# Reading the first batch's expert output back before the second's is stored, block by block

## The edit

The tiles of batch 0 (0 to 5) are loaded back once the half units that hold its tokens are stored; how many these are is computed with the plan, by one more matmul and six small VectorE operations. The tiles 0 to 2 get a place of their own, 3 to 5 lie behind the buffers of the units. Tiles 6 to 11 wait for all stores as before, and w_r is loaded after them. ScalarE weights tiles 0, 1, 2, 5, 7, 9, 11; VectorE 3, 4, 6, 8, 10. Only tiles 0 to 2 are turned ahead of block 0's k products; 3 to 5 are turned behind all eight of them, 6 to 9 behind the first tile's r and v products, 10 and 11 behind the second's. The low part of w_r is made on GpSimd, its high part on ScalarE within block 0's k products. The first pass of the loop over blocks is written out. Cut to its core:

```diff
-        (yT,) = lay(RAW, KEEP, ("yT", [P, KD, BLOCKS * (HB + 1)]))
+        EARLY_BACK = 3
+        (y_early, yT) = lay(RAW, KEEP, ("y_early", [P, EARLY_BACK, D]), ("yT", [P, KD, BLOCKS * (HB + 1)]))
         c_bufs = lay(TEMP, REST, *[(f"kk{i}", [P, HB]) for i in range(KK)], *[(f"mix{i}", [P, HB]) for i in range(KD)])
         kk, mix = c_bufs[0:KK], c_bufs[KK:]
-        ro_bufs = lay(KEEP, TEMP, *[(f"r_sb{i}", [P, D]) for i in range(3)], *[(f"o_sb{i}", [P, D]) for i in range(3)])
-        r_sb, o_sb = ro_bufs[0:3], ro_bufs[3:6]
-        WR_TILE = 8
-        (wr_raw,) = lay(TEMP - 4 * KD * D, TEMP, ("wr_raw", [P, 2, 2 * D]))
-        assert TEMP - 4 * KD * D >= KEEP + 4 * WR_TILE * D
+        UNIT_TILES = 8
+        r_sb = [y_early[:, i, :] for i in range(3)]
+        o_sb = [keep[:, UNIT_TILES + 1 + i, :] for i in range(3)]
+        BACK = TEMP + 4 * (KK + KD) * HB
+        wr_raw = [flat(keep[:, UNIT_TILES - 2:UNIT_TILES, :]), *lay(BACK, TEMP + 16384, ("wr_raw1", [P, 2 * D]))]
         wr_parts = [x.rearrange("p (c o) n -> p c (o n)", o=2) for x in (wrh, wrl)]
...
 
+        def y_tile(n):
+
+            if n < EARLY_BACK:
+                return y_early[:, n, :]
+            return keep[:, UNIT_TILES + n - EARLY_BACK if n < NC else n - NC, :]
+
         def yT_bank(n):
 
-            return n if n < 3 else 4 + n % 4
-
+            return (0, 1, 2, 7, 5, 6, 0, 1, 2, 3, 0, 1)[n]
+
+        weighted_by_act, weighted_by_dve = (0, 1, 2, 5, 7, 9, 11), (3, 4, 6, 8, 10)
+
+        def weighted(n):
+
+            if n in weighted_by_act:
+                return s["yw_act"], weighted_by_act.index(n) + 1
+            return s["yw_dve"], weighted_by_dve.index(n) + 1
 
...
-            sp.wait_ge(s["x_stored"], 16 * NT)
-            sp.dma_start(wr_raw.rearrange("p c (o n) -> p (c o) n", n=D), w_r.rearrange("(c p) n -> p c n", p=P)).then_inc(s["wr_in"], 16)
-
...
 
+            sp.wait_ge(s["half_plan_done"], 2)
+            first_batch = [sp.value_load(half_plan[0:1, a:a + 1], min_val=E - 1, max_val=UNITS_MAX) for a in range(2)]
             total = all_units(sp)
+            for a in range(2):
+                sp.wait_ge(y_out[a], first_batch[a] * 16 + 16)
+            raw_free(E - 1, 1)
+
+            def load_y(n):
+                sp.dma_start(y_tile(n), y_dram[n * P:(n + 1) * P, :]).then_inc(y_in[n], 16)
+
+            for n in range(NC):
+                load_y(n)
             for a in range(2):
                 sp.wait_ge(y_out[a], total * 16 + 16)
             sp.wait_ge(s["x_ps_done"], total * 2 + 2)
-            for n in range(NT):
-                if n == WR_TILE:
-                    sp.wait_ge(s["wrl_done"], 2)
-                sp.dma_start(keep[:, n, :], y_dram[n * P:(n + 1) * P, :]).then_inc(y_in[n], 16)
+            for n in range(NC, NT):
+                load_y(n)
+            for i in range(2):
+                sp.dma_start(by(wr_raw[i], 2), w_r[2 * i * P:2 * (i + 1) * P, :].rearrange("(c p) n -> p c n", p=P)).then_inc(s["wr_in"], 16)
 
...
             for a in range(2):
                 pool.wait_ge(x_in[a], total * 16 + 16)
+            for c in range(2):
+                pool.wait_ge(s["wrh_done"], c + 1)
+                pool.tensor_tensor(out=wr_parts[1][:, c, :], in0=wr_raw[c], in1=wr_parts[0][:, c, :].bitcast(F32),
+                                   op=ALU.subtract).then_inc(s["wrl_done"], 1)
 
...
             total = all_units(act)
-            act.wait_ge(s["wr_in"], 16)
             act.wait_ge(s["y_ps"], total * 2 + FIRST)
-            for c in range(2):
-                act.activation(wr_parts[0][:, c, :], wr_raw[:, c, :], ACT.Copy).then_inc(s["wrh_done"], 1)
+
+            def wr_high():
+
+                act.wait_ge(s["wr_in"], 32)
+                for c in range(2):
+                    act.activation(wr_parts[0][:, c, :], wr_raw[c], ACT.Copy).then_inc(s["wrh_done"], 1)
 
             def y_weighted(n):
                 act.wait_ge(y_in[n], 16)
-                act.activation(keep[:, n, :], keep[:, n, :], ACT.Copy, scale=num[:, n:n + 1]).then_inc(s["yw_act"], 1)
+                act.activation(y_tile(n), y_tile(n), ACT.Copy, scale=num[:, n:n + 1]).then_inc(s["yw_act"], 1)
 
...
             act.wait_ge(s["num_done"], 1)
-            y_weighted(1)
+            for n in range(3):
+                y_weighted(n)
+            act.wait_ge(s["part_l"], PARTS + E * CH)
             yT_copy(1)
-            y_weighted(3)
-            y_weighted(5)
             act.wait_ge(s["yT_dve"], 2)
             act.wait_ge(s["yT_act"], 1)
             act.wait_ge(s["edge_done"], 1)
             act.wait_ge(s["omu_done"], 1)
             mix_high(0, 0, 0, first=True)
+            mix_high(0, 1, 1)
+            kk_high(0, range(0, 4))
+            wr_high()
+            kk_high(0, range(4, KF))
+            y_weighted(5)
             yT_copy(3)
             yT_copy(5)
-            y_weighted(7)
-            y_weighted(9)
-            mix_high(0, 1, 1)
-            kk_high(0, range(0, 4))
+            sigmoid(0, 0)
+            for n in (7, 9, 11):
+                y_weighted(n)
+            act.wait_ge(s["yT_dve"], 3)
+            act.wait_ge(s["yT_act"], 3)
+            act.wait_ge(s["edge_done"], 2)
+            mix_high(1, 0, 2)
             yT_copy(7)
             yT_copy(9)
-            y_weighted(NT - 1)
-            kk_high(0, range(4, KF - 1))
-            yT_copy(NT - 1)
-            kk_high(0, [KF - 1])
+            sigmoid(0, 1)
+            yT_copy(11)
+            sigmoid(0, 2)
+            mix_high(1, 1, 3)
+            kk_high(1)
             act.wait_ge(s["yT_dve"], NT // 2)
             act.wait_ge(s["yT_act"], NT // 2)
-            act.wait_ge(s["edge_done"], 2)
-            with act.Fori(0, BLOCKS - 1) as blk:
+            act.wait_ge(s["edge_done"], 3)
+            with act.Fori(1, BLOCKS - 1) as blk:
...
             dve.tensor_scalar(slots[:, :], psS0[:, 0:COLS], behind[:, 0:1], None, ALU.add).then_inc(s["slots_done"], 1)
 
+            dve.tensor_scalar(halves[:, :], psK[0:1, 2 * E - 1:2 * E], float(P - 1), None, ALU.add).then_inc(s["half_plan_done"], 1)
             link(dve.tensor_scalar(cnti[:, :], psK[0:1, 0:E], float(PAIR - 1), None, ALU.add))
             link(dve.tensor_single_scalar(cnti[:, :], cnti[:, :], 8, ALU.arith_shift_right))
...
+
+            dve.wait_ge(s["half_plan_done"], 1)
+            link(dve.tensor_single_scalar(halves[:, :], halves[:, :], 7, ALU.arith_shift_right))
+            link(dve.scalar_tensor_tensor(out=halves[:, :], in0=tcum[:, E - 1:E], scalar=2.0, in1=halves[:, :], op0=ALU.mult, op1=ALU.add))
+            link(dve.tensor_scalar(half_plan[:, 0:1], halves[:, :], 1.0, None, ALU.add))
+            dve.tensor_single_scalar(half_plan[:, 0:1], half_plan[:, 0:1], 1, ALU.arith_shift_right)
+            link(dve.tensor_single_scalar(half_plan[:, 1:2], halves[:, :], 1, ALU.arith_shift_right))
+            dve.sem_inc(s["half_plan_done"], 1)
 
...
-            for c in range(2):
-                dve.wait_ge(s["wrh_done"], c + 1)
-                dve.tensor_tensor(wr_parts[1][:, c, :], wr_raw[:, c, :], wr_parts[0][:, c, :].bitcast(F32),
-                                  ALU.subtract).then_inc(s["wrl_done"], 1)
-
...
             dve.wait_ge(s["num_done"], 1)
-            y_weighted(0)
-            y_weighted(2)
             yT_copy(0)
             yT_copy(2)
-            y_weighted(4)
-            y_weighted(6)
             dve.wait_ge(s["yT_dve"], 2)
             dve.wait_ge(s["yT_act"], 1)
+            edge(1)
             mix_low(0, 0, 0)
+            mix_low(0, 1, 1)
+            kk_low(0)
+            y_weighted(3)
+            y_weighted(4)
             yT_copy(4)
+            dve.wait_ge(s["yT_dve"], 3)
+            dve.wait_ge(s["yT_act"], 3)
+            mix_low(1, 0, 2)
+            for n in (6, 8, 10):
+                y_weighted(n)
+            result(0, 0)
             yT_copy(6)
-            y_weighted(8)
-            y_weighted(10)
-            mix_low(0, 1, 1)
-            kk_low(0, range(0, 4))
             yT_copy(8)
+            result(0, 1)
             yT_copy(10)
-            kk_low(0, range(4, KF))
+            dve.wait_ge(s["yT_dve"], 5)
+            edge(BLOCKS // 2 + 1)
+            mix_low(1, 1, 3)
+            result(0, 2)
+            kk_low(1)
             dve.wait_ge(s["yT_dve"], NT // 2)
             dve.wait_ge(s["yT_act"], NT // 2)
-
-            for n in (1, BLOCKS // 2 + 1):
-                ins = dve.tensor_copy(yT[:, :, n * (HB + 1):n * (HB + 1) + 1], yT[:, :, n * (HB + 1) - 1:n * (HB + 1)])
-            ins.then_inc(s["edge_done"], 1)
-            with dve.Fori(0, BLOCKS - 1) as blk:
+            with dve.Fori(1, BLOCKS - 1) as blk:
                 mix_low(blk + 1, 0, blk * 2 + 2)
...
             pe.matmul(psQ[:, 0:E * NT], lhsT=ones[:, :], rhs=upto[:, :], start=False, stop=True).then_inc(s["place_ps"], 1)
```

(87 more changed lines are left out.)

## The computation

```python
# B, S, D, E, F = 2, 768, 512, 8, 1024
# second layer, for each token of batch b; e is the token's expert
h = np.maximum(x[b, s] @ w1[e], 0.0)
out[b, s] = p[e] * (h @ w2[e])
# third layer; x is the output above, x_prev the same shifted by one token
xk = mu_k * x + (1.0 - mu_k) * x_prev
xr = mu_r * x + (1.0 - mu_r) * x_prev
k = np.maximum(xk @ w_k, 0.0)
v = k * k @ w_v
r = 1.0 / (1.0 + np.exp(-(xr @ w_r)))
return (r * v)
```

## The kernel as it stood

| | |
|---|---|
| time, median of 3 runs | 474.72 us (472.32 to 477.49) |
| profiled execution, span | 471.9 us |
| PE busy | 443.7 us (94%) |
| DVE busy | 263.5 us (56%) |
| ACT busy | 193.6 us (41%) |
| POOL busy | 94.7 us (20%) |
| PE's share of the chain that ended last | 90% |
| share of that chain of the loads keep<-y_dram | 1% |

### One profiled run, no edit

The page is one execution under the profiler, slowest core; times in us unless marked ns, Lnnn a source line. Parts: engine busy times, 40 slices in busy tenths (PEclk is TensorE's granted clock), DMA queues, the critical chain, the costliest instruction groups (busy, mean ns, idle before and its releaser), DMA issues.

```text
span 471.9 us, 8162 instructions
## 1 busy us (share of the span) xinstructions
PE 443.7 (94%) x2895; PEld 399.7 (85%) x2896; DVE 263.5 (56%) x421; ACT 193.6 (41%) x306; POOL 94.7 (20%) x102
## 2 busy tenths in 40 slices
PE   6799998579999999999999992899999999999997
PEld 6798897578989898989898981798899889889985
DVE  2776895673747474748383835885154454615401
ACT  1134332063636363635353532786245344624400
POOL 2535760421414141414141410000000000000000
PEclk9899999799999999999999997899999999999999
DMA  6999973153565756565658404400100010010001
GB/s 214 408 401 341 344 303 113 45 174 142 187 264 174 281 188 267 186 258 186 259 189 344 156 22 144 146 1 0 46 24 0 22 44 0 0 44 22 1 22 44
DMA packets 28476, 70.88 MB, mean 150 GB/s; under 512 B 3170, under 2 KB 4194, under 8 KB 28452
## 3 DMA queue, kind: packets, MB, share of 16 engines
q1 hardware_dynamic: 22946, 57.95, 33.8%
q0 software_dynamic: 2816, 9.18, 5.2%
q10 hardware_dynamic: 2690, 3.44, 2.0%
HBM read 59.79 MB, written 10.76 MB: 150 GB/s over the span
## 4 chain that ended last, share of the span: by engine, by line
PE 90%; DMA 4%; DVE 2%; issue 1%; POOL 1%; SPq 1%; ACT 0%; DVEq 0%; POOLq 0%; ACTq 0%
PE bank L1038 24%; PE bank L1040 24%; PE bank L1039 24%; PE bank L967 3%; PE bank L943 2%; PE bank L956 2%; PE bank L977 2%; PE bank L985 2%; PE bank L1049 2%; PE bank L931 2%; DMA keep<-y_dram 1%; PE bank L992 1%; DMA decay<-powers_dram 1%; POOL slot_col L420 1%; DMA powers_dram<-pw 1%
## 5 line engine op out<-in xcount | busy, mean ns | idle before, releaser
L1038 PE MATMUL bank<-xh,wh 128*128 128x256 f32 x256 | 72.6, 284 | 2.4 <-DVE xl L790 2.4
L806 DVE TENSOR_TENSOR wl<-raw,wh 128x1024 fp32r<-128x1024 f32 x64 | 73.4, 1219 | 1.6 <-ACT wh L508 1.6
L1040 PE MATMUL bank<-xh,wl 128*128 128x256 f32 x256 | 72.6, 283 | 0.0
L1039 PE MATMUL bank<-xl,wh 128*128 128x256 f32 x256 | 72.6, 283 | 0.0
L508 ACT ACTIVATE wh<-raw 128x1024 fp32r<-128x1024 f32 x64 | 61.7, 1052 | 1.5 <-issue 1.4
L1038 PEld LDWEIGHTS bank<-xh,wh 128*128 128x128 f32 x256 | 49.2, 192 | 3.0 <-DVE xl L790 2.7
L1038 PE MATMUL bank<-wh,hh 128*128 128x512 f32 x128 | 50.7, 396 | 0.0
L1039 PE MATMUL bank<-wl,hh 128*128 128x512 f32 x128 | 50.0, 391 | 0.0
L1040 PE MATMUL bank<-wh,hl 128*128 128x512 f32 x128 | 50.0, 390 | 0.0
L1039 PEld LDWEIGHTS bank<-xl,wh 128*128 128x128 f32 x256 | 49.2, 192 | 0.3
L1040 PEld LDWEIGHTS bank<-xh,wl 128*128 128x128 f32 x256 | 49.2, 192 | 0.0
(11 more groups left out here) (161 smaller groups left out, 842.9 us busy)
## 6 DMA issues: line engine op xcount, KB each, us to landing
raw<-in_w_dram SPq DMA_DIRECT2D x64, 512.0 KB, 6.3
qk_sb<-in_qk_dram SPq DMA_DIRECT2D x12, 512.0 KB, 6.7
kv_sb<-in_kv_dram SPq DMA_DIRECT2D x12, 512.0 KB, 5.6
x_dram<-keep ACTq DMA_DIRECT2D x12, 256.0 KB, 5.8
keep<-y_dram SPq DMA_DIRECT2D x12, 256.0 KB, 5.8
out_dram<-o_sb SPq DMA_DIRECT2D x12, 256.0 KB, 2.0
raw<-in_w_k_dram SPq DMA_DIRECT2D x4, 512.0 KB, 10.0
raw<-in_w_v_dram SPq DMA_DIRECT2D x4, 512.0 KB, 7.5
```

Of the source, the lines that this page charges most:

```text
L806: dve.tensor_tensor(parts[1 - p][1][:, c, :], raw[:, c, :], parts[1 - p][0][:, c, :].bitcast(F32), ALU.subtract).then_inc(s["part_l"], 1)
L1038: pe.matmul(ps, lhsT=a_high, rhs=b_high, start=start, stop=False)
L1039: pe.matmul(ps, lhsT=a_high, rhs=b_low, start=False, stop=False)
L1040: return pe.matmul(ps, lhsT=a_low, rhs=b_high, start=False, stop=stop)
```

## Forecast, written ahead of the run

TensorE was taken to bound the span: 8.2 us gained in the gap, given back by +1.9 (sixteen transposes), +3.6 and +3.1 us (waits), sum +0.4, plus +3 us of clock, giving 478 us, range 473 to 483.

## Measured

Run time went up by 1.7%.

The changed kernel took 483.86 us (median of 4, 482.99 to 484.81), the kernel before 476.0 us beside it (median of 4, 472.32 to 477.49): ratio 1.017, 95% interval 1.0117 to 1.0223. It is slower by about 8 us.

The account below looks back on a forecast made before the run.

Parts of the forecast that it names:

- The gap shrinks by 8.2 us: Between the last expert unit and block 0's first k product: batch 0's earlier load starts that product near 292.7, gaining 8.2 us.
- TensorE waits about 3.6 us ahead of the first r product: In block 0, tiles 3 to 5 are weighted only after VectorE's last kk, so TensorE stands about 3.6 us.
- w_r on GpSimd stays off the path: Making w_r's low part on GpSimd was taken to stay off the path, with no time added for it.
- The wait ahead of tile 6 is 3.1 us: Behind block 0's first r and v tile: tile 6, weighted behind VectorE's half of block 1's mix, comes late, +3.1 us.
- The clock costs 3 us: First k products run before the clock is back, and two stands may lower it again: +3 us, the least certain term.
- The sum: Gap gain, moved transposes and two waits in block 0 come to +0.4 us; the clock adds +3 us.
- The planning stays off the path: Computing the plan for the early load was taken to stay off the path, with no time added for it.

## Review

### Why the prediction was wrong

The measured outcome is 8 us slower, 483.86 us. The prediction was 478 us with a range to 483; it had the direction right, though slower by over 1% stood at 0.38 there, below within 1% at 0.49. Two of its terms were too small: a wait of TensorE, because a cost of moving work to GpSimd was put at nothing, and the lower clock. The baseline moved too, from 474.72 to 476.0 us.

The main cause of the loss is the order of work in block 0. TensorE stands idle twice in it, ahead of tiles 3 to 5 and ahead of tile 6, and works at the lower clock behind the gap and behind the first of these waits. The measure is the stretch from the last expert matmul to block 1's first k product, 60.6 us in the kernel before and 69.1 us in the changed one. With two changes of order alone (tiles 3 to 5 turned between the k products, batch 1's tiles weighted ahead of the first sigmoid and of block 1's mix) it was 58.0 us and the kernel took 472.24 us; the two waits were gone, and with them the drop of the clock behind the first. With the order kept and TensorE kept busy by dummy transposes in all three idle times it was 62.4 us: the lower clock costs the changed kernel 6.7 us.

- **The gap shrinks by 8.2 us: right.** It went from 16.8 to 8.6 us. The working behind it was less exact than the result: tile 2 weighted near 288.1 us and about 4 us more give 292.1 us and not the 292.7 used. Counted without the 0.9 us by which the measured execution ran late, the weighting started at 287.4 us and the first k product at 292.7, 5.2 us behind it; that both errors cancelled is luck. With only the early load undone the kernel took 489.47 us and that stretch 75.2 us, 6.1 us more. In a mended order the early load is worth 7.0 us.
- **TensorE waits about 3.6 us ahead of the first r product: too small, through "w_r on GpSimd stays off the path".** This is the first step that failed. The idle time measured 5.8 us (4.91 and 0.89). With w_r's low part put back on VectorE it was 3.6 us, as forecast, and the stretch fell by 4.5 us. GpSimd's subtractions end before TensorE needs their result; what they hold up is VectorE. Two of its operations with two SBUF inputs took 1.65 and 2.74 us instead of 0.55, and they are in the chain of kk (the squares of k and their low parts, which VectorE makes) that ends in tile 3's weighting.
- **The wait ahead of tile 6 is 3.1 us: right in kind.** It measured 2.66 us. With the weighting moved ahead of the sigmoid and of the mix it went away, and the stretch fell by 2.7 us.
- **The clock costs 3 us: the term that failed most.** It costs 6.7 us. The k products took 19.2 us from first to last and 16.5 with the clock held up, so they alone use up 2.6 of the 3 us; the first r and v tile lost about 2.3 us more, the transposes of tiles 3 to 5 1.3 (2.82 against 1.53 us), and the gap itself 0.4. The two errors are linked, as far as one trace each can show it: with the wait shortened from 5.8 to 3.6 us, the clock was back at 1.00 when the first r product started.
- **The sum.** The forecast was +0.4 us of waits and moved work, and +3 us of clock. Measured: +1.8 and +6.7, together 8.5 us in the traces. The kernel before spent part of its own gap at the lower clock, and what that cost it was not measured, so of the loss 6.7 us are the largest share that the clock can have and 1.8 us the smallest for the rest. From the rows of the waits it is about the same: 2.2 us more than forecast ahead of the first r product and 0.4 less ahead of tile 6, added to +0.4, are +2.2 us.
- **The planning stays off the path: right.** From the computed slots to the first expert matmul it was 9.2 us in both kernels (88.45 to 97.61 and 89.33 to 98.51 us).

The hold by GpSimd could have been read in the kernel before. Its timeline in the attention layer, where GpSimd makes low parts as well:

```profile
56.65 2.36 POOL L401 TENSOR_TENSOR wl<-raw,wh 128x1024 fp32r<-128x1024 f32 x1 [1.75 <-ACT wh L468]
57.32 2.23 DVE L678 TENSOR_TENSOR dstate<-state,pw 128x512 f32<-128x512 f32 x1
...
58.97 1.51 POOL L394 TENSOR_TENSOR kdec<-kv_sb,decay 128x512 f32<-128x512 f32 x1
...
59.59 0.86 DVE L690 TENSOR_TENSOR state<-bank,dstate 64x256 f32<-64x256 f32 x2
...
60.48 0.69 DVE L673 TENSOR_TENSOR qsT<-qk_sb,pw 128x512 f32<-128x512 f32 x1
```

A VectorE product of two SBUF tensors of 128x512 takes 0.69 us alone and 2.23 us beside GpSimd. The prediction has no term for what runs beside GpSimd's operation.

The Trainium skill, GPSIMD Engine Reference, § 8 Key points, says that GpSimd shares its SBUF interfaces with VectorE and contends with operations that have two SBUF inputs; the trace agrees, with 2.74 against 0.55 us. On the clock, the Trainium skill, TensorE: Matmul & The Clock Gate, § What's actually happening, names two states, 1.2 GHz after idleness and 2.4 GHz after sustained work; the granted clock here was 0.50 or 1.00 by turns, which agrees.

What the best version shows: the idea of the change is good. With tiles 3 to 5 turned between the k products, batch 1's tiles weighted ahead of the first sigmoid, and w_r's low part on VectorE, the kernel took 469.91 us, ratio 0.99 (0.9828 to 0.9972) to the kernel before; with the early load alone taken out of it, 477.64 us. With w_r's low part left on GpSimd it took 472.24 us.

Open: why the clock falls ahead of the experts and in their first microseconds in some executions and not in others, which goes with the several us by which they differ; and which idle times let it fall. In the changed kernel 2.66 us without a matmul left it at 1.00, while in the kernel with only tiles 3 to 5 moved it was at 0.50 behind 2.94 us. The length alone does not tell: 2.69 us left it at 1.00 with w_r's low part on VectorE, and were followed by 0.57 from 332 to 336 us with dummy transposes in the first gap.

### What to carry to other kernels

Work that is taken out of a gap must find a place where the busy engine does not wait for it: queue small preparations whose data is there ahead of instructions that wait for that engine, not behind them. Price an idle time of TensorE of some microseconds twice, once as waiting and once as the matmuls behind it at half the clock, and the second price as a risk: not every such time brought it here. Before an elementwise operation moves to GpSimd, look at what VectorE does in those microseconds: its operations with two SBUF inputs took up to five times as long here, so work off the path for GpSimd can hold VectorE's path.

### What the runs showed of the hardware

- A VectorE operation with two SBUF inputs that started while a GpSimd operation with two SBUF inputs ran ended 0.4 to 0.5 us behind it: 2.74 and 1.65 us for operations that take 0.55, 2.23 us for one of a size that takes 0.69. One that started together with a GpSimd product, at 20.27 us of the kernel before, took 0.68 us. An addition with one input in PSUM started beside a GpSimd product at 59.59 us and took 0.43 us each (two in 0.86 us).
- 98 transposes of the 128x128 identity matrix kept the granted clock at 1.00 through three stretches; in the changed kernel it fell in two of them. They took 6.7 us off the stretch in the traces.
- The clock's drop can come elsewhere: with one idle time mended or filled, the clock fell in another (in that of 2.94 us with tiles 3 to 5 moved; behind the k products and again from 332 us with only the first gap filled).
